# Tile 0 of a fused attention and two-MoE kernel: x's high halves copied by ScalarE, other places for two steps

### What does this kernel compute?

```python
B, H, S, D = 4, 8, 576, 64; factor = 4          # 2304 tokens, d_model 512, d_ff 2048
q_d, k_d, v_d = (x.reshape(B, H, Sd, factor, D).mean(axis=3) for x in (q, k, v))
out_up = np.repeat(sm_attn(q_d, k_d, v_d), factor, axis=2)
scores = scale * np.matmul(q, k.transpose(0, 1, 3, 2))
scores = np.where(np.abs(pos[:, None] - pos[None, :]) < factor, scores, -1e9)
attn = np.exp(scores - np.max(scores, axis=-1, keepdims=True))
attn = attn / (np.sum(attn, axis=-1, keepdims=True) + 1e-09)
x = out_up + np.matmul(attn, v)                  # then to (2304, 512)
h = x @ w_in;  x = (h * (1.0 / (1.0 + np.exp(-h)))) @ w_out
h = x @ w2_in; r = np.maximum(h, 0.0); out = (s * (r * r) + b) @ w2_out
```

### What was edited?

In tile 0 ScalarE copies x's high halves (`x_pair_high`), in the even slots behind the tanh of the slot's first up block; VectorE did it before, right behind x_f. VectorE subtracts for the low halves (`x_pair_low`) behind the maxima of the next head. ScalarE copies the averaged attention out of pO (`evacuate`) at the end of the slot that summed it, ahead of the last `g_high` (with `UPS[u][1:]`); before it did that at the start of the next slot, behind that `g_high`. In the tiles by rows without tables of their own (3 to 6) the v sums of the last slot move from its start to its end. The rest of the diff drops parameters and tests that tile 0 does not need.

```diff
--- before.py
+++ after.py
@@ -391,7 +391,7 @@
 
         def v_pairs(t, u):
             now = tuple(v for v in units(t, u) if v % 2 == 0)
-            return V_PAIRS_IN.get((t, u), (now, (), ()) if u == H - 1 else ((), now, ()))
+            return V_PAIRS_IN.get((t, u), ((), (), now) if u == H - 1 else ((), now, ()))
 
         def weigh_in(t, u):
             return WEIGH_IN.get(t, WEIGH).get(u, ((), (), ()))
@@ -1014,32 +1014,36 @@
 
                         sc.activation(y_sb[:, m, :], pY[:, m, 0:T1], ACT.Copy, scale=0.5).then_inc(L[0].y_evac, 1)
 
-                def slot(h, u, t, fill=False):
-
-                    if w := unit(h, u - 1):
-                        evacuate(w)
-                    if u == 1:
-                        tanh1(t, CARRIED)
-                        g_high(L[0], t, CARRIED, 2, T1)
-                    if fill and u:
-                        fill_both(0, 2 * u - 1 + FILLED_AHEAD)
-                    if u == 0 and not (isinstance(t, int) and t == 0):
-                        y_out1(t - 1)
+                def x_pair_high(w):
+
+                    n, half, par, batch, u = w
+                    sc.wait_ge(x_summed, n + 1)
+                    copy(x1[:, par, 0, u // 2, :], x_f[:]).then_inc(x_hi, 1)
+
+                def slot(h, u):
                     ups = UPS[u]
                     together = len(ups) if u == 0 else 1
+                    if u == 1:
+                        tanh1(0, CARRIED)
+                        g_high(L[0], 0, CARRIED, 2, T1)
+                    if u:
+                        fill_both(0, 2 * u - 1 + FILLED_AHEAD)
                     for f in ups[:together]:
-                        tanh1(t, f)
-                    if fill and 2 * u + FILLED_AHEAD < NF:
+                        tanh1(0, f)
+                    if u and u % 2 == 0:
+                        x_pair_high(unit(h, u - 1))
+                    if 2 * u + FILLED_AHEAD < NF:
                         fill_in(0, 2 * u + FILLED_AHEAD)
                     for f in ups[:together]:
-                        g_high(L[0], t, f, 2, T1)
-                    if fill and 2 * u + FILLED_AHEAD < NF:
+                        g_high(L[0], 0, f, 2, T1)
+                    if 2 * u + FILLED_AHEAD < NF:
                         fill_out(0, 2 * u + FILLED_AHEAD)
-                    if w := unit(h, u + 1):
-                        exps(w)
+                    exps(unit(h, u + 1))
                     for f in ups[together:]:
-                        tanh1(t, f)
-                        g_high(L[0], t, f, 2, T1)
+                        tanh1(0, f)
+                    evacuate(unit(h, u))
+                    for f in ups[together:]:
+                        g_high(L[0], 0, f, 2, T1)
 
                 def first_slot(u):
 
@@ -1135,8 +1139,8 @@
 
                 def tile0(h):
                     for u in range(H):
-                        slot(h, u, 0, True)
-                    evacuate(unit(h, H - 1))
+                        slot(h, u)
+                    x_pair_high(unit(h, H - 1))
 
                 def x2_high(t, chunks, T=T2):
                     sc.wait_ge(x2_loaded, 16 * t + 16)
@@ -1264,11 +1268,12 @@
                                      o.outs[0:D, 0:HALF].rearrange("p (a r) -> p a r", r=POOL),
                                      o.o_down[0:D, :].unsqueeze(2).to_broadcast([D, DQ, POOL]),
                                      ALU.add).then_inc(x_summed, 1)
-                    if u % 2:
-                        ve.wait_ge(x_summed, n + 1)
-                        ve.tensor_copy(x1[:, par, 0, c, :], x_f[:]).then_inc(x_hi, 1)
-                        ve.wait_ge(x_hi, half * C + c + 1 - C)
-                        split_lo(ve, x1[:, par, 1, c, :], x_f[:], x1[:, par, 0, c, :], x1_ready)
+
+                def x_pair_low(w):
+                    n, half, par, batch, u = w
+                    c = u // 2
+                    ve.wait_ge(x_hi, half * C + c + 1 - C)
+                    split_lo(ve, x1[:, par, 1, c, :], x_f[:], x1[:, par, 0, c, :], x1_ready)
 
                 def gate1(t, f):
 
@@ -1291,27 +1296,25 @@
                     split_lo(ve, w_in[:, 1, :, f * P:(f + 1) * P], stage_in[:, n % WSLOTS],
                              w_in[:, 0, :, f * P:(f + 1) * P], win_ready)
 
-                def slot(h, u, t, fill=False):
-                    if w := unit(h, u - 1):
-                        evacuate(w)
-                    if u == 1:
-                        gate1(t, CARRIED)
-                    if fill and u:
-                        fill_both(0, 2 * u - 1 + FILLED_AHEAD)
-                    if w := unit(h, u):
-                        pT_copy(w)
+                def slot(h, u):
                     ups = UPS[u]
                     together = len(ups) if u == 0 else 1
+                    if u:
+                        evacuate(unit(h, u - 1))
+                    if u == 1:
+                        gate1(0, CARRIED)
+                    if u:
+                        fill_both(0, 2 * u - 1 + FILLED_AHEAD)
+                    pT_copy(unit(h, u))
                     for f in ups[:together]:
-                        gate1(t, f)
-                    if w := unit(h, u + 1):
-                        maxima(w)
-                    if fill:
-                        fill_both(0, 2 * u + FILLED_AHEAD)
-                    if w := unit(h, u + 1):
-                        normalise(w)
+                        gate1(0, f)
+                    maxima(unit(h, u + 1))
+                    if u and u % 2 == 0:
+                        x_pair_low(unit(h, u - 1))
+                    fill_both(0, 2 * u + FILLED_AHEAD)
+                    normalise(unit(h, u + 1))
                     for f in ups[together:]:
-                        gate1(t, f)
+                        gate1(0, f)
 
                 def first_slot(u):
 
@@ -1453,10 +1456,11 @@
 
                 def tile0(h):
                     for u in range(H):
-                        slot(h, u, 0, True)
+                        slot(h, u)
                         if u == H // 2:
                             set_edges()
                     evacuate(unit(h, H - 1))
+                    x_pair_low(unit(h, H - 1))
 
 
                 ve.memset(x1[:, 1, 0, 0, :].bitcast(F32), 0.0).then_inc(zeroed, 1)
```

### What does the profiler show before the change?

The page is one execution under the profiler, slowest core; times in us unless marked ns, Lnnn a source line. Parts: engine busy times, 40 slices in busy tenths (PEclk is TensorE's granted clock), DMA queues, the critical chain, the costliest instruction groups (busy, mean ns, idle before and its releaser), DMA issues.

```text
span 930.6 us, 15634 instructions
## 1 busy us (share of the span) xinstructions
PE 920.2 (99%) x5969; PEld 847.5 (91%) x5969; DVE 440.2 (47%) x909; ACT 372.9 (40%) x999; POOL 460.1 (49%) x444
## 2 busy tenths in 40 slices
PE   8999999999999999999999999999999999999998
PEld 8998999999999999999999988888888888888897
DVE  5578536667476475674655642232224223322232
ACT  5665444544534435445345532232223223322322
POOL 7677568779687687784652222222222222222222
PEclk9999999999999999999999999999999999999999
DMA  6655353442523433324017420020002000100100
GB/s 168 198 153 174 94 145 83 107 124 56 123 74 82 117 82 90 109 50 97 1 42 222 148 93 1 1 91 1 0 1 90 0 0 0 68 0 0 41 6 23
DMA packets 87170, 68.75 MB, mean 74 GB/s; under 512 B 38720, under 2 KB 73024, under 8 KB 87104
## 3 DMA queue, kind: packets, MB, share of 16 engines
q1 hardware_dynamic: 86944, 67.71, 26.4%
q10 hardware_dynamic: 160, 0.15, 0.1%
HBM read 52.76 MB, written 15.08 MB: 73 GB/s over the span
## 4 chain that ended last, share of the span: by engine, by line
PE 85%; POOL 5%; DVE 3%; issue 2%; ACT 2%; DMA 1%; SPq 1%; ACTq 0%; POOLq 0%; DVEq 0%
PE pH L897 21%; PE pY L912 21%; PE pY L833 16%; PE pH L828 16%; PE pS L644 3%; POOL weighted L1622 2%; POOL g_hl L337 1%; PE pS L647 1%; PE pH L795 1%; PE pO L714 1%; POOL vd_f L1576 1%; PE pY L856 1%; PE pO L670 1%; POOL vd_sum L1580 1%; DVE act L1276 0%
## 5 line engine op out<-in xcount | busy, mean ns | idle before, releaser
L337 POOL TENSOR_TENSOR g_hl<-act,g_hl 128x288 fp32r<-128x288 f32 (+2 forms) x208 | 199.3, 958 | 439.1 <-ACT g_hl L938 438.7
L833 PE MATMUL pY<-g_hl,w_out_hl 128*128 128x288 f32 x1536 | 236.6, 298 | 1.5 <-POOL g_hl L337 1.5
L833 PEld LDWEIGHTS pY<-g_hl,w_out_hl 128*128 128x128 f32 x1536 | 211.6, 188 | 3.5 <-POOL g_hl L337 2.5
L828 PE MATMUL pH<-x_hl,w_in_hl 128*128 128x288 f32 x1428 | 212.2, 296 | 0.0
L897 PE MATMUL pH<-x_hl,w_in_hl 128*128 128x512 f32 (+1 forms) x960 | 208.7, 368 | 0.0
L912 PE MATMUL pY<-w_out_hl,g_hl 128*128 128x512 f32 x864 | 207.8, 390 | 0.0
L897 PEld LDWEIGHTS pH<-x_hl,w_in_hl 128*128 128x128 f32 x960 | 169.0, 188 | 30.9
L828 PEld LDWEIGHTS pH<-x_hl,w_in_hl 128*128 128x128 f32 x1428 | 196.1, 188 | 0.2 <-DVE act L1276 0.2
L912 PEld LDWEIGHTS pY<-w_out_hl,g_hl 128*128 128x128 f32 x864 | 161.3, 188 | 33.0 <-POOL g_hl L337 0.3
L1509 DVE TENSOR_TENSOR act<-act 128x512 f32<-128x512 f32 (+1 forms) x80 | 55.5, 693 | 269.9 <-ACT act L1183 269.9
L938 ACT ACTIVATE g_hl<-act 128x288 fp32r<-128x288 f32 (+2 forms) x208 | 103.8, 500 | 192.3 <-DVE act L1511 103.9
(11 more groups left out here) (147 smaller groups left out, 778.3 us busy)
## 6 DMA issues: line engine op xcount, KB each, us to landing
qk_f<-qk SPq DMA_DIRECT2D x32, 292.0 KB, 3.2
vd_f<-vp SPq DMA_DIRECT2D x64, 144.0 KB
stage_in<-w_in SPq DMA_DIRECT2D x32, 256.0 KB, 3.1
stage_out<-w_out SPq DMA_DIRECT2D x32, 256.0 KB, 3.1
v_loc<-vp SPq DMA_DIRECT2D x24, 240.0 KB, 4.8
score_bands<-act SPq DMA_DIRECT2D x48, 114.8 KB, 2.6
x_scratch<-y_sb SPq DMA_DIRECT2D x8, 576.0 KB, 3.2
out<-o_sb SPq DMA_DIRECT2D x18, 256.0 KB, 2.1
```

The costliest lines, as they stand in the source:

```text
L337: eng.tensor_tensor(lo, full, hi.bitcast(F32), ALU.subtract).then_inc(signal, 1)
L828: last = pe.matmul(pH[:, f % 2, 0:T1], w_in[:, wp, c, f * P:(f + 1) * P], x1[:, par, mp, c, :], start=c + n == 0, stop=c == C - 1 and n == 2)
L833: last = pe.matmul(pY[:, c, 0:T1], w_out[:, wp, f, c * P:(c + 1) * P], g_hl[:, f % RING, mp, 0:T1], start=f + n == 0, stop=f == NF - 1 and ...
```

### How long did it take before?

| | |
|---|---|
| median of 3 runs | 934.35 us (934.07 to 935.02) |
| the profiled execution | 932.44 us, span 930.6 us |
| TensorE (PE) busy | 920.2 us, 99% of the span |
| VectorE (DVE) busy | 440.2 us, 47% |
| ScalarE (ACT) busy | 372.9 us, 40% |
| GpSimd (POOL) busy | 460.1 us, 49% |
| chain that ended last | PE 85%, POOL 5%, DVE 3%, issue 2%, ACT 2%, DMA 1% |
| granted TensorE clock | 0.998 of full |

### What was predicted before the run?

TensorE, busy in 99% of the span, was taken as the bound, so only its waits could be gained: 934.35 - 2.3 - 1.2 = 930.8 us, stated as 931.0 for a possible new wait; range 929.8 to 933.2.

### What happened to the run time?

Run time went down by 0.63%.

The changed kernel took 928.72 us (median of 6, 927.27 to 930.45), the kernel before beside it 934.99 us (6, 934.07 to 936.27): a ratio of 0.9937, with a 95% interval of 0.9922 to 0.9951, or 6.3 us less. Measured twice more, on other chips, the same pair gave 0.9956 (0.9939 to 0.9972) and 0.9936 (0.9920 to 0.9952).

The account below looks back on a forecast made before the run.

Parts of the forecast that it names:

- 0.2 us back: At the seam to tile 1: a small part may return as a new wait, so 931.0 instead of 930.8 us.
- 2.4 us together: Tile 0: two waits of TensorE's transposes until VectorE has read pO into x_f; both expected to go, -2.3 us.
- 0.41 us: Ends of tiles 3, 4 and 5: last down block waits for g behind GpSimd's row sums; moving them gives -1.2 us.
- a cast of 3.42 us: Tile 0, VectorE: one cast of x's high half took 3.42 us; the head after it made TensorE wait 1.42 us.
- Emptying pO one ScalarE copy earlier: Tile 0: one of the changes from which both waits were expected to go, within the -2.3 us.
- The feared slowdown: Tile 0: ScalarE waits for attention sums, g late, TensorE pays 0.5 us in seven slots, near 936.5; slower 0.04.
- Tile 2 and tile 6: No gain counted there: tile 6 has no such unit left and tile 2 has its own table.

### Why was the prediction wrong?

The prediction was 931.0 us, from 934.35 us less 3.5 us and 0.2 us back, with 929.8 us as the low bound. The direction and the two waits that go were right, the size was too small: 928.72 us against 934.99 us in the same measurement, 6.3 us less, and 929.16 against 933.74 us and 928.34 against 934.08 us on two further chips, 4.6 and 5.7 us less.

**Main cause of the gain: TensorE, busy 99% of the span, lost two kinds of wait, and at their places they were worth 4.8 us.** In tile 0 its transposes waited twice for x_f, which VectorE made late; the starts of the same matmuls in the traces of the two kernels draw apart there by 1.09 and 1.59 us, 2.7 us together. In the last slots of tiles 3, 4 and 5 the last down block waited for g's low half behind GpSimd's sums; the starts draw apart by 0.69 us each time, 2.07 us. Timed, the change in tile 0 alone gave 2.2 us (ratio 0.9978, 0.9969 to 0.9987), the sums moved alone 1.5 us (0.9986, 0.9971 to 1.0), and the whole on that chip 4.6 us (0.9956, 0.9939 to 0.9972).

**The step that failed is the size of both terms.** The prediction took the idle time that the profile lists before a matmul as the price of a wait: "2.4 us together" for tile 0, so -2.3 us, and "0.41 us" for each last slot, so -1.2 us. Measured from start to start they were 2.7 and 2.07 us, 4.8 us and not 3.5. In steady state these matmuls start some 131 ns apart, though each is listed with some 0.3 us; the end is thus drawn past the next start, and the idle time counted from there misses a part. At the wait in tile 3 the start comes 705 ns after the one before it, and the next one 234 ns later: (705 - 131) + (234 - 131) = 677 ns, for 0.41 us of listed idle time. In tile 0 the two waits of 0.93 and 1.42 us have starts 1,222 and 1,713 ns apart, 1.09 and 1.58 us over the usual step. The longer the wait, the smaller the share that is missed: the three short ones were undersized by 0.8 us together, the two long ones by 0.3 us. The Trainium skill says of this, in Perfetto Trace Analysis (Tensor Engine Instruction), that the profiler estimates a matmul's end from its size and a delay instead of observing it; the trace agrees, as ends and next starts overlap by some 0.17 us (0.30 listed, 0.131 to the next start).

With 4.8 in place of 3.5 the prediction's sum would be 929.6 us, already under its low bound. That settles 1.3 of the 2.8 us between the gain forecast and the 6.3 us of the first measurement, the largest of three; in the second, 4.6 us, it leaves nothing over. What the rest was is not shown.

**VectorE's long cast was not the cause that it looked like.** The prediction named a cast of 3.42 us ahead of the wait of 1.42 us. In a second profile of the unchanged kernel that cast took 0.77 us, and TensorE still waited 0.93 and 0.82 us. The cause is the whole queue of VectorE's work ahead of x_f, of which the cast is one part. At the second wait another part, which the prediction did not name, stood right ahead of x_f: 1.1 us of small fills of a mask for tile 1, which held x_f back by some 0.5 us. With the cast given to ScalarE at the old place the kernel took 931.2 us, with cast and subtraction left on VectorE but put behind the maxima 931.85 us, beside 933.21 us without either; in the profile of each both waits are gone.

**Emptying pO one ScalarE copy earlier did nothing.** The prediction counted it among the reasons. Put into the kernel before alone it measured 1.0013 of before (0.9999 to 1.0027): the first wait fell to 0.22 us and the second grew to 1.80 us, as VectorE reached x_f 2.2 us after the copy was there. The changed kernel without it took 928.96 us. The feared slowdown, ScalarE held by the attention sums and g late, did not show either: the changed kernel has no wait of TensorE for g in tile 0. That rival was also priced wrongly: seven slots at 0.5 us on top of the 930.8 us with the old waits gone are 934.3 us, not 936.5.

**Tile 2 and tile 6 came out as said.** The prediction had them gain nothing, and the difference of starts does not move at the end of tile 2 nor, for tile 6, between 435 and 475 us.

**A part comes back at the seam to the second layer, which the prediction looked for at the seam to tile 1.** In tile 7 ScalarE waits for weights of the second layer (4.4, 3.6 and 3.8 us in the three profiles of the changed kernel, 1.7 and 2.7 us in the two of before), it and VectorE run late for the tile, and TensorE pays: 1.8, 1.0 and 1.2 us in the three profiles of the changed kernel, none in the two of the kernel before. But it does not take the shorter tiles 3 to 5: two versions with tiles 3 to 5 as before (pO emptied earlier alone, and the cast on ScalarE alone) had 3.5 and 3.3 us of that wait and lost 0.9 and 0.7 us. At the seam to tile 1 0.3 us came back in two of the three.

**What stays open.** By the starts of their matmuls the three profiled executions of the changed kernel end 2.2 to 3.1 us ahead of the first profile of the kernel before, while the medians differ by 6.3, 4.6 and 5.7 us. The profiled executions of the kernel before (932.4 and 933.1 us) lie under its medians of 933.2 to 935.0 us, and two of the three of the changed kernel (930.4 us both) are the slowest of their six. So these pairs of profiles understate the gain. The 4.8 us of the two places lie inside the intervals of the second and third measure, and barely inside that of the first (0.9949 against 0.9922 to 0.9951). But the changed kernel's profiles give 1.0 to 1.8 us of it back in tile 7, so the medians fit only if the timed executions of the kernel before lose time there too, or those of the changed kernel less. Versions with those tiles unchanged did lose it in two profiles; for the kernel before itself no run here shows it. Putting x's load for the second layer later or in four parts removed TensorE's loss in tile 7 in the one profile of each, but timed at 929.85 and 929.17 us it gained nothing.

### What carries over to other kernels?

Take the price of a wait of TensorE from start to start of the matmuls around it, less their usual distance, not from the idle time listed beside it: here 0.68 us for a listed 0.41 us, and 1.3 of the 4.8 us sat in such differences. When an engine is late at a hand-over, look at all that stands ahead of the hand-over in its queue; moving work behind it did as much as giving it to another engine, and one spectacularly long operation in one trace may be chance and explain little. A gain of 5 us in a kernel whose executions differ by 4 to 6 us needs the medians of many runs and two or three profiles of each side before it is split into causes.

### What did the runs show of the hardware?

The same cast of 128x288 on VectorE took 0.72, 3.42, 0.73 and 0.31 us within one execution, 0.77 us in place of the 3.42 us in another, and 1.10 to 1.37 us for three of the four in the version with pO emptied earlier; ScalarE's copy of the same tile took 0.43 to 0.45 us every time. The long one was not unique: of the five profiles with the cast at this place two have it, the second in the kernel before with x's load put later (3.29 us). During it GpSimd ran one operation after another, in the kernel before:

```profile
75.70 3.42 DVE L1269 CAST x_hl<-x_f 128x288 fp32r<-128x288 f32 x1
75.79 0.80 POOL L337 TENSOR_TENSOR g_hl<-act,g_hl 128x288 fp32r<-128x288 f32 x1
76.56 1.28 POOL L337 TENSOR_TENSOR w_out_hl<-stage_out,w_out_hl 128x512 fp32r<-128x512 f32 x1
77.80 1.15 POOL L1561 TENSOR_TENSOR pair<-qk_f 128x580 f32<-128x580 f32 x1
79.02 0.67 POOL L1565 TENSOR_TENSOR d_f<-pair 128x290 f32<-128x290 f32 x1
```

It ends at 79.12, within 0.2 us of the end of the third operation of GpSimd (78.95). The other long one, against the same three operations, ends at 80.59, and the third of them at 80.43:

```profile
77.27 0.81 POOL L337 TENSOR_TENSOR g_hl<-act,g_hl 128x288 fp32r<-128x288 f32 x1
77.30 3.29 DVE L1270 CAST x_hl<-x_f 128x288 fp32r<-128x288 f32 x1
```

The Trainium skill, in SBUF — State Buffer (Who interferes with whom), has VectorE's casts able to enter modes in which they contend with GpSimd for a shared pair of ports, held for a whole instruction by whichever issued first. The rows fit this in part, but each long cast spans three instructions of GpSimd and not one, and in the other execution the cast took 0.77 us with GpSimd just as busy. So the cause was argued here and not shown.

The start-up, from the first record to the 60th matmul, took 12.2 to 14.9 us in the fourteen profiles, whichever kernel it was (13.5 and 13.8 us in the two of the kernel before, 13.7, 13.0 and 14.6 us in the three of the changed one). The mean granted clock was 0.998 in some executions and 1.0 in others; on one chip 8 executions of before at 0.998 had a mean of 934.2 us and 20 at 1.0 one of 933.6 us, so it decides little.
